# Loads of the next step issued one at a time, each after the landing of the one in front, with unit 1's key transposes moved forward

**Profile.** How to read it: one execution, slowest core, us unless ns; L and a number is a source line. 1 busy time by engine, 2 the same in 40 slices (tenths; PEclk the granted TensorE clock), 3 DMA queues, 4 the chain that set the end, 5 groups by cost and what they waited for, 6 DMA issues and landing times.

```text
span 993.9 us, 24729 instructions
## 1 busy us (share of the span) xinstructions
PE 974.3 (98%) x10904; PEld 838.1 (84%) x10904; DVE 449.1 (45%) x798; ACT 366.4 (37%) x693; POOL 137.4 (14%) x213
## 2 busy tenths in 40 slices
PE   5899999999999999999999999999999999999998
PEld 5798899988888888889999888888888888888886
DVE  6788777775868543433344222232222222222222
ACT  4565644445353444334345332221221221222212
POOL 2689402010202011000017310000000000000000
PEclk9999999999999999999999999999999999999999
DMA  7655142332311010000023100000000000000000
GB/s 245 215 180 177 44 165 73 98 105 66 109 61 41 3 55 1 0 1 1 1 72 119 48 1 1 32 1 1 32 1 1 32 1 0 32 1 1 33 1 32
DMA packets 19563, 51.69 MB, mean 52 GB/s; under 512 B 2561, under 2 KB 3585, under 8 KB 19457
## 3 DMA queue, kind: packets, MB, share of 16 engines
q1 hardware_dynamic: 18960, 49.94, 15.2%
q10 hardware_dynamic: 496, 0.17, 0.1%
HBM read 44.21 MB, written 4.72 MB: 49 GB/s over the span
## 4 chain that ended last, share of the span: by engine, by line
PE 91%; DVE 5%; issue 1%; ACT 1%; DMA 1%; POOL 0%; SPq 0%; DVEq 0%; ACTq 0%
PE mlp_ps L603 33%; PE h_ps L579 30%; PE mlp_ps L579 19%; PE att_ps L493 4%; DVE rkwd L700 2%; PE att_ps L504 1%; PE att_ps L517 1%; PE att_ps L530 1%; PE att_ps L546 1%; PE att_ps L471 1%; DVE A L684 1%; DMA rkwd<-rkw_in 1%; DVE rkwd L717 1%; DVE A L669 0%; DVE X_lo L737 0%
## 5 line engine op out<-in xcount | busy, mean ns | idle before, releaser
L603 PE MATMUL mlp_ps<-G,W 128*128 128x384 f32 (+1 forms) x1008 | 217.6, 359 | 0.0
L753 DVE TENSOR_TENSOR G<-act,G 128x512 fp32r<-128x512 f32 (+1 forms) x184 | 124.5, 677 | 159.8 <-ACT G L966 159.7
L603 PEld LDWEIGHTS mlp_ps<-G,W 128*128 128x128 f32 x1008 | 181.0, 188 | 17.2
L966 ACT ACTIVATE G<-act 128x512 fp32r<-128x512 f32 (+1 forms) x184 | 109.4, 594 | 188.5 <-PE mlp_ps L603 87.3
L748 DVE TENSOR_TENSOR act<-act,h_ps 128x512 f32<-128x512 f32 x72 | 49.6, 688 | 282.2 <-ACT act L955 282.2
L579 PE MATMUL h_ps<-XH,W_rest 128*128 128x512 f32 x540 | 176.0, 389 | 0.0
L603 PE MATMUL mlp_ps<-G,W_rest 128*128 128x512 f32 x540 | 132.3, 389 | 0.0
L579 PE MATMUL mlp_ps<-XH,W 128*128 128x384 f32 (+1 forms) x420 | 130.9, 374 | 1.2 <-ACT XH L940 0.9
L603 PEld LDWEIGHTS mlp_ps<-G,W_rest 128*128 128x128 f32 x540 | 101.2, 188 | 21.6 <-ACT G L966 0.5
L579 PEld LDWEIGHTS h_ps<-XH,W_rest 128*128 128x128 f32 x540 | 101.4, 188 | 21.0
L579 PE MATMUL h_ps<-X_lo,W_rest 128*128 128x512 f32 x270 | 105.0, 389 | 0.0
(11 more groups left out here) (94 smaller groups left out, 1083.1 us busy)
## 6 DMA issues: line engine op xcount, KB each, us to landing
rkwd<-rkw_in SPq DMA_DIRECT2D x62, 384.0 KB, 3.7
W_raw<-w_in SPq DMA_DIRECT2D x16, 384.0 KB, 4.7
rkwd<-v_in SPq DMA_DIRECT2D x16, 384.0 KB, 3.7
W_rest_raw<-w_in SPq DMA_DIRECT2D x10, 576.0 KB, 3.6
out<-X SPq DMA_DIRECT2D x18, 256.0 KB, 2.2
W_first_raw<-w_in SPq DMA_DIRECT2D x2, 576.0 KB, 4.2
X<-Y SPq DMA_DIRECT2D x15, 72.0 KB, 2.6
X<-Y ACTq DMA_DIRECT2D x1, 72.0 KB, 3.0
```

Source lines behind the costliest of these rows:

```text
L603: last = nc.tensor.matmul(mlp_ps[:, k, 0:w], weights(second, f, wp, at + k * P), G[buffer(n)][:, gp, 0:w], start=(f == 0 and p == 0), stop ...
L753: nc.vector.tensor_tensor(g[:, 1, 0:w], act_sb[buffer(n)][:, 0:w], g[:, 0, 0:w].bitcast(fp32), ALU.subtract).then_inc(s_glo, 1)
L966: nc.scalar.activation(G[buffer(n)][:, 0, 0:w], act_sb[buffer(n)][:, 0:w], ACT.Copy).then_inc(s_ghi, 1)
```

**Starting point.**

| what | value |
|---|---|
| measured time, median of 3 (lowest to highest) | 995.23 us (994.3 to 998.15) |
| the profiled execution: its time / its span | 995.71 us / 993.9 us |
| PE (TensorE matmul) busy | 974.3 us, 98% |
| DVE (VectorE) busy | 449.1 us, 45% |
| ACT (ScalarE) busy | 366.4 us, 37% |
| POOL (GpSimd) busy | 137.4 us, 14% |
| share of the chain that ended last: PE / DVE / DMA | 91% / 5% / 1% |
| granted TensorE clock over the span | 1.00 |

**Task.**

```python
# batch 4, 8 heads, 768 positions, head_dim 48
for t in range(S):
    kt, vt, rt, wt = (k[:, :, t], v[:, :, t], r[:, :, t], w[:, :, t])
    cur = np.einsum('bhd,bhe->bhde', u[None] * kt, vt)
    y[:, :, t] = np.einsum('bhd,bhde->bhe', rt, state + cur)
    state = wt[:, :, :, None] * state + np.einsum('bhd,bhe->bhde', kt, vt)
x = y.transpose(0, 2, 1, 3).reshape(3072, 384)
h = x @ w_in                                # 384 -> 2048
x = (h * np.clip(h + 3.0, 0.0, 6.0) / 6.0) @ w_out   # -> 384
return ((x @ w_a) * (x @ w_b)) @ w_out2     # 384 -> 1536 -> 384
```

**Patch.** On SyncE, the loads of step 1 and of the values of step 0 are put in a new order, and each waits until the one in front of it has landed; the six first loads and slice 0 stay as they were. On GpSimd, the two units' decay levels of step 0 are interleaved in another order. On TensorE, `turn_keys(0, 1)` stands ahead of `own_chunks(0, 0)` and `updates(0, 1)` ahead of `chunks_in_front(0, 0)`. On VectorE, `raise_level(1, 0, FIRST)` stands between the two `sum_states` of step 0.

```diff
--- before.py
+++ after.py
@@ -327,25 +327,32 @@
                 load_k(0, x)
                 load_w(0, x)
             load_slice(0)
+            sp.dma_start(ident, ident_d).then_inc(s_ident, 16)
+
+            sp.wait_ge(s_slice[0], 16)
+            load_k(1, 0)
+            sp.wait_ge(s_rk[2], 16)
+            load_r(1, 0)
+            sp.wait_ge(s_rk[2], 32)
             sp.wait_ge(s_slot[0], FIRST + 1)
             load_q(1, 0)
-            sp.dma_start(ident, ident_d).then_inc(s_ident, 16)
-
+            sp.wait_ge(s_rk[2], 48)
+            load_k(1, 1)
+            sp.wait_ge(s_rk[3], 16)
+            load_r(1, 1)
+            sp.wait_ge(s_rk[3], 32)
             sp.wait_ge(s_slot[1], FIRST + 1)
-            load_k(1, 0)
-            load_r(1, 0)
-            sp.wait_ge(s_slot[0], 3 + 1)
             load_q(1, 1)
-            load_k(1, 1)
-            load_r(1, 1)
-            sp.wait_ge(s_slot[0], 4 + 1)
+            sp.wait_ge(s_rk[3], 48)
             load_v(0, 0)
+            sp.wait_ge(s_v[0], 16)
             load_v(0, 1)
-            sp.wait_ge(s_slot[0], TOP + 1)
+            sp.wait_ge(s_v[1], 16)
             load_w(1, 0)
+            sp.wait_ge(s_w[2], 16)
+            load_w(1, 1)
+            sp.wait_ge(s_w[3], 16)
             load_slice(1)
-            sp.wait_ge(s_slot[1], TOP + 1)
-            load_w(1, 1)
             for s in range(1, NSTEP + 1):
                 pack(s - 1)
                 if s == NSTEP:
@@ -430,11 +437,13 @@
 
             pool.wait_ge(s_up[0], 1)
             decay(0, 0, 0)
+            decay(0, 0, 1)
             pool.wait_ge(s_up[1], 1)
             decay(0, 1, 0)
-            for i in range(1, NL):
-                for x in range(2):
-                    decay(0, x, i)
+            for i in range(1, NL - 1):
+                decay(0, 1, i)
+                decay(0, 0, i + 1)
+            decay(0, 1, NL - 1)
             for s in range(NSTEP):
                 fills = (((0,), (), ()), (range(1, 8), (8,), (9,)), (range(10, NF1), (), ()))[s] if s < 3 else ((), (), ())
 
@@ -623,10 +632,10 @@
             turn_keys(0, 0)
             level(0, 1, TOP)
             updates(0, 0)
+            turn_keys(0, 1)
             own_chunks(0, 0)
-            turn_keys(0, 1)
+            updates(0, 1)
             chunks_in_front(0, 0)
-            updates(0, 1)
             own_chunks(0, 1)
             chunks_in_front(0, 1)
             for s, i, n in places():
@@ -797,8 +806,8 @@
             take_scores(0, 1, 3)
             raise_level(0, 1, TOP)
             sum_states(0, 0)
+            raise_level(1, 0, FIRST)
             sum_states(0, 1)
-            raise_level(1, 0, FIRST)
             for x in range(2):
                 take_odd_y(0, x)
             for s, i, n in places():
```

**Estimate beforehand.** TensorE, busy without a gap from 45 to 70 us, was taken to carry a late start nearly whole to the end: shift 9.9 us, half a microsecond returning, 995.2 + 9.4 = 1004.6 us, range 1001.0 to 1008.0.

**Outcome.** Change in run time: +1.3%.

The changed kernel took 1009.12 us (median of 4, 1004.66 to 1011.7) against 995.64 us (median of 4): ratio 1.0134, 95% interval 1.0118 to 1.0151. It is slower by 13.5 us, and its executions lie 7 us apart, where those of the kernel before lie 4 us apart. The profiled execution was the shortest: 1004.66 us, span 1002.9 us, 9.0 us over the span before. A second trace of the same kernel, taken with the experiments, is of an execution of 1010.24 us, close to the median; both are read here.

The account below looks back on a forecast made before the run.

Parts of the forecast that it names:

- The main cause: In the prologue on SyncE, ten loads issued singly ahead of weight slice 1 delay the splitting of X by 9.9 us.
- The new orders on the engines: On TensorE, GpSimd and VectorE, the reordered work moves things by a microsecond or two; the loads decide more.
- The step of the chain: In SyncE's queue, each lone load takes 3.2 us plus 0.1 us; ten steps of 3.3 us put slice 1's issue at 43.95.
- the other side: Loads landing in the stores' 2.2 us: 2.3 us steps, about 996 or 994 us; within 0.5%: 0.05, faster: 0.02.
- The last link: At the end of SyncE's chain, weight slice 1 is issued at 43.95 us and lands at about 47.2.
- One wait at the end of the chain: ScalarE waits for slice 1 until 47.2 us, then 0.84 us rounding and 0.98 us y; X split at about 49.2.
- all of this is over before slice 1 is there: Earlier loads land late (queries 30.6 us, values 34 and 37, decays 40.6 and 43.8), but before slice 1.
- What comes back: Of the 9.9 us shift of X's splitting, half a microsecond returns, VectorE having step 1's first mask copy done.
- The sum: For the whole kernel, 995.2 + 9.4 = 1004.6 us, range 1001.0 to 1008.0; slower by over 0.5%: 0.93.

**Why the prediction was right in its cause and wrong in its size.**

**The main cause.** Ten loads, each issued only after the one in front has landed, stand ahead of weight slice 1 and of y's store, and the MLP's first block can't be split before both. The chain takes 31.5 and 34.8 us in the two traces of the changed kernel, and X is split 8.1 and 12.3 us later than before. With the landing waits alone left out and all else of the change kept, the kernel took 997.1 us (1.0009 of the kernel before); with only those of the first six loads left out it took 994.7 us (0.9989). With them it takes 1009.1 to 1009.3. So the waits are the cause, and without those ahead of the values the four that remain have room: slice 1 lands at 33 us, 3 us before it is wanted. Landing after landing is slow because loads in flight together overlap: the first seven loads, issued from 0.74 to 3.55 us in the kernel before without such waits, had all landed by 10.85 us, 1.4 us a load, where the chain needs 3.15 and 3.5.

**The new orders on the engines move little.** The prediction gave them a microsecond or two at most. Right with the loads issued freely: 1.0009 (0.9998 to 1.002). With the loads late one of them has a cost of its own that no run isolates: VectorE works on unit 0's decays of step 1 ahead of its second sum of states, and stood 2.5 us for their landing in the shortest execution.

**The step of the chain.** The prediction took 3.2 us for a load alone plus 0.1 us, from one row, and 33.0 us for the ten. The traces have 31.5 and 34.8 us: right on average over the two, by luck, since the landing of a lone 384 KB load isn't one number. In the shortest execution it was 3.0 to 3.2 us, once 3.6; in the one near the median 3.6 to 4.0 for the first four, 4.1 for the last, and 3.0 for the others. It was never the 2.2 us of the stores, by which the prediction let the time end on the other side. The Trainium skill, "DMA: Bandwidth & Descriptors", section "Anatomy of one DMA", puts a fixed part of about 2.0 us beside the bytes at 436 GB/s on each DMA that GpSimd issues; for loads of this size that is an estimate of 2.9 us. SyncE issues these, and their shortest landings, mostly 3.0 us, agree; the longer ones don't. A fixed part of this kind would be paid ten times in a row by such a chain.

**The last link.** The prediction let slice 1 land after 3.2 us, like a load of decays alone in the queue. It took 3.4 us in the shortest execution and 4.7 us in the one near the median. No wait stands behind it, so y's store and three more slices follow at once; but they need not be the reason, as slice 1 took 4.5 us with nothing behind it when only the first six loads went without waits. Why it differs stays open.

**One wait at the end of the chain.** The prediction named ScalarE's wait for slice 1 as what holds the splitting of X. That is the last to end, but not alone: with the rounding of slice 1 moved behind the splitting, the kernel still took 1007.3 us, since y's store, which the prediction left out, stands in the same queue behind the last decays and landed at 47.9 us. With the store also taken out of that queue and issued by ScalarE it took 1005.3 us. Of some 13.5 us, then, 4 are the tail's (slice 1 and the store). The rest was lost without them: in the loads ahead, through the queries' copies (in the trace near the median ScalarE stood for 10.6 us until unit 0's and again until unit 1's, 17.1 us together) and, last to end, the decays, which VectorE in its new order needs ahead of its second sum of states; and in part at half clock, which stretched 2.6 us of TensorE's work ahead of the MLP to 4.1 in that run. The prediction's sentence that all of this is over before slice 1 is there was right for the end point, and wrong as a picture of where the time is lost.

**What comes back.** This is the step that failed: the prediction took the shift of X's splitting, 9.9 us, and subtracted 0.5 us for VectorE being ahead by then. In the traces nothing comes back, and 0.9 and 2.2 us are added. Nothing would have come back at full clock either: from the splitting of X to the third group of nine MLP matmuls it is 10.4 us in the kernel before, and 10.4 in the changed one without its landing waits. What is added goes with TensorE's granted clock, which falls to 0.50 for about 10 us (2.4 to 1.2 GHz), after TensorE had waited 2.5 us for the last sum of states in the shortest execution and 5.4 us for X in the other. The first nine matmuls of the MLP then took 3.2 us in both, against 2.15 in the kernel before; later groups take 1.76 at full clock. The second nine took 2.9 us only in the execution near the median, where the clock fell later, within the wait for X, so that more of the 10 us met the MLP. The Trainium skill, "TensorE: Matmul & The Clock Gate", section "What's actually happening", calls the throttled state the default that activity releases; the traces agree in that 0.50 rises to 1.00 only once TensorE has come back to work, but 7.8 us without a matmul, from 25.8 us on in the shortest execution, left the clock at 1.00. No run changed the clock alone: filling the gaps with 40 spare matmuls gave 1010.2 us, with other standstills and half-clock stretches of its own. But the stretch goes with the clock in every trace. It took 10.2 to 10.4 us in the three that kept 1.00 (the kernel before, the change without landing waits, and with only the last four of them), 10.4 beside a standstill of 0.7 with the spare matmuls, where the clock was back at 1.00, and 11.2 to 13.0 in the four that entered it at 0.50.

**The sum.** 995.2 + 9.4 = 1004.6 us was predicted, 1001.0 to 1008.0 as the range; the execution traced first took 1004.66 us, but the median is 1009.1. The match with the first is luck: there X was split 1.8 us earlier than predicted (47.4 us against 49.2), and 0.9 us was added behind it instead of 0.5 taken off. In the execution of 1010.24 us the difference from the forecast is 14.5 - 9.4 = 5.1 us: slice 1 issued 1.0 us later than predicted, its landing 1.5 us longer, and 2.2 us more instead of 0.5 us less behind the splitting of X, 2.7 us; 0.1 us is rounding. The executions between aren't traced, so how the median divides is an estimate from these two.

**What to carry to other kernels.**

A wait for a landing between loads turns bandwidth into latency: ten loads of 384 KB, each waiting for the one in front, took 31.5 to 34.8 us, and without the waits slice 1, the eleventh, was issued by 17.3 us. Before such a chain is put in, count its steps up to the first thing that a bound engine needs, and look for what stands in the same queue behind it, stores included, and for engines whose new order needs one of the late loads; keep it to loads that have room, as the values, decays and slice 1 had when the six in front of them went at once. When a prologue becomes longer, reckon with its idle time at the end too: the stage behind it may begin at half clock, and a chain of landings makes the time vary from execution to execution.

**What the runs showed of the hardware that was not expected.**

- A load of 384 KB with no other load in flight landed in 2.8 to 4.4 us. The spread is there for the same program and the same place in the queue: the first one of the chain took 3.2 us in one execution and 4.0 in another, the last one 3.1 and 4.1.
- A 72 KB store issued by SyncE took 2.5 or 2.6 us in the three traces in which slices stood only behind it, and 3.2 to 4.5 us in the four in which slice 1 had been issued 0.4 us ahead of it. Issued by ScalarE, stores of this size took 2.6 to 4.1 us.
- The clock didn't fall with the longest gap. In the shortest execution of the changed kernel TensorE was idle from 25.8 to 33.5 us and the clock stayed at 1.00 until past 42 us, when it fell at the end of a gap of 2.5 us. Windows of that trace:

```profile
26.00:33.00 7.00, 0.00 (x0) 0.00 (x0) 0.79 (x1) 3.11 (x8) 2.23 (x4) 1.00 0.41 114
...
42.00:44.00 2.00, 1.33 (x48) 1.33 (x49) 1.33 (x6) 0.00 (x0) 1.43 (x4) 0.59 0.56 128
44.00:46.00 2.00, 2.00 (x85) 2.00 (x82) 1.57 (x3) 0.52 (x1) 1.24 (x5) 0.50 0.80 243
```

What decides which gap brings the fall stays open.
- With the last five loads (values, decays, slice 1) still one at a time the kernel took 994.7 us, with none of the waits 997.1, each measured beside the kernel before on its own chip; the intervals of their ratios (0.9977 to 1.0001 and 0.9998 to 1.002) just meet, so a small gain from pacing the tail is possible and not shown.
